# Transposes from 64-row halves, with three products and copies moved between engines

## The diff under test

Every transpose of 128 rows becomes two, of rows 0 to 63 and of rows 64 to 127, which write to the two halves (banks) of a paired PSUM tensor; the k transposes had this form already. The readers on ScalarE and VectorE take the new layout. PSUM is now four pairs instead of three pairs and two single banks, so w, b and the state move to pairs that other parts use too. The product of k with the reciprocal decays goes from GpSimd to VectorE, and the two copies of b into `kb` go from VectorE to ScalarE. The sequences ORDER, FINISH and START and the constants for the elimination steps are new. The diff, without FINISH and small consequences:

```diff
-        pair = [ctx.enter_context(nc.psum_tensor(f"pair{i}", [P, 2, 512], F32)) for i in range(3)]
-        single = [ctx.enter_context(nc.psum_tensor(f"single{i}", [P, 1, 512], F32)) for i in range(2)]
+        pair = [ctx.enter_context(nc.psum_tensor(f"pair{i}", [P, 2, 512], F32)) for i in range(4)]
...
         loaded = {n: [sem(f"loaded_{n}{i}") for i in range(NATS[n])] for n in names}
 
         ORDER = {
-            "PE": [("g", 0), ("p", 0), ("gs", 0), ("qt", 0), ("a", 9), ("w", 11), ("z", 0), ("dn", 10), ("ys", 0),
-                   ("k", 1), ("vz", 0), ("yt", 0), ("n", 9), ("st", -1), ("rr", 0), ("r", 2), ("b", 10), ("ak", 1),
-                   ("xy", 0)],
-            "ACT": [("load a0", 9), ("load w0", 11), ("rates", 2), ("load k0", 2), ("load b1", 10), ("r", 1),
-                    ("b", 9), ("p", 0), ("gs", 0), ("load b0", 10), ("qt", 0), ("load k1", 3), ("z", 0), ("w", 11),
-                    ("k", 1), ("vz", 0), ("load w1", 12), ("st", -1), ("dense", 0), ("inverse", 0), ("load a1", 10)],
-            "DVE": [("ak", 0), ("inverse", 0), ("x", -1), ("y", -1), ("scan", 10), ("a", 9), ("dense", 0), ("bk", 0),
-                    ("dn", 10), ("n", 9), ("bn", 10), ("rr", 0)],
-            "POOL": [("kn", 1), ("step", 0), ("step", 0), ("step", 0), ("stTc", -1), ("step", 0), ("total", -1),
-                     ("step", 0), ("step", 0), ("step", 0), ("step", 0), ("step", 0)],
-            "SP": [("load v1", 1), ("load v0", 1), ("system", 8), ("load r0", 2), ("solved", 1), ("load r1", 2),
-                   ("dense", -1), ("unit", 8), ("y", -1), ("inverse", 1)],
+            "PE": [("g", 0), ("p", 0), ("gs", 0), ("qt", 0), ("w", 11), ("a", 9), ("z", 0), ("k", 1), ("dn", 10),
+                   ("vz", 0), ("ys", 0), ("n", 9), ("yt", 0), ("rr", 0), ("st", -1), ("ak", 1), ("r", 2), ("xy", 0),
+                   ("b", 10)],
+            "ACT": [("load a1", 9), ("load b0", 10), ("load w0", 11), ("r", 1), ("rates", 2), ("load k0", 2),
+                    ("b", 9), ("load k1", 2), ("p", 0), ("gs", 0), ("qt", 0), ("load b1", 10), ("w", 11), ("z", 0),
+                    ("k", 1), ("vz", 0), ("load w1", 13), ("dense", -1), ("st", -1), ("inverse", 0), ("load a0", 10),
+                    ("bk", 1)],
+            "DVE": [("ak", 0), ("inverse", 0), ("x", -1), ("y", -1), ("kn", 1), ("scan", 10), ("a", 9), ("dn", 10),
+                    ("dense", -1), ("n", 9), ("rr", 0), ("bn", 10)],
+            "POOL": [("step", 0), ("step", 0), ("step", 0), ("step", 0), ("stTc", -1), ("step", 0), ("total", -1),
+                     ("step", 0), ("step", 0), ("step", 0), ("step", 0)],
+            "SP": [("dense", -2), ("load r0", 2), ("load r1", 2), ("load v1", 1), ("system", 8), ("solved", 1),
+                   ("load v0", 2), ("unit", 8), ("y", -1), ("inverse", 1)],
         }
...
         START = {
-            "PE": [("w", 3), ("n", 6), ("k", 17), ("r", 16), ("ak", 17), ("b", 5), ("dn", 4), ("a", 4)],
-            "ACT": [("load k1", 13), ("load b1", 4), ("load a1", 3), ("load w0", 1), ("load a0", 3), ("load k0", 5),
-                    ("load b0", 3), ("b", 5), ("w", 2), ("load w1", 0), ("k", 15)],
-            "DVE": [("n", 3), ("scan", 0), ("a", 2), ("step", 0), ("dn", 1), ("step", 0), ("bn", 1)],
+            "PE": [("b", 6), ("w", 3), ("n", 6), ("k", 19), ("dn", 4), ("ak", 19), ("a", 3), ("r", 18)],
+            "ACT": [("load b1", 4), ("w", 2), ("load k0", 7), ("load w0", 1), ("load w1", 1), ("load k1", 16),
+                    ("load a1", 2), ("b", 5), ("k", 16), ("load a0", 2), ("load b0", 4)],
+            "DVE": [("n", 3), ("kn", 13), ("a", 1), ("scan", 0), ("step", 0), ("dn", 1), ("step", 0), ("bn", 1)],
             "POOL": [("step", 0), ("step", 0), ("step", 0), ("step", 0), ("step", 0), ("step", 0), ("step", 0),
                      ("step", 0)],
-            "SP": [("unit", 12), ("load r0", 13), ("load r1", 11), ("system", 11)],
+            "SP": [("load r1", 17), ("unit", 12), ("load r0", 15), ("system", 11)],
         }
         START_LEN, FINISH_FROM = 20, 21
         VECTOR_STEPS, VECTOR_FROM = 19, 10
         FIRST_STEP = {0: 0, 1: 1177}
-        SOLVE_FROM, SOLVE_AT = [3, 3, 5, 5, 5, 5, 8], 8
+        SOLVE_FROM, SOLVE_AT = [3, 6, 5, 5, 5, 5, 6], 10
         OPENS = {"gs": "g", "xy": "ys"}
         MORE = {"yt": "ys"}
         READERS = {"xy": ("x", "y")}
-        BANK = {"g": 2, "p": 3, "qt": 3, "a": 1, "w": 4, "z": 0, "dn": 3, "ys": 1, "k": 2, "vz": 0, "n": 2, "st": 4,
-                "rr": 0, "r": 3, "b": 4, "ak": 2}
-        bank_of = {n: (pair + single)[at] for n, at in BANK.items()}
+        BANK = {"g": 2, "p": 3, "qt": 3, "a": 1, "w": 2, "z": 0, "dn": 3, "ys": 1, "k": 2, "vz": 0, "n": 2, "st": 3,
+                "rr": 0, "r": 3, "b": 0, "ak": 2}
+        bank_of = {n: pair[at] for n, at in BANK.items()}
         OUTS = {"qt": 2, "z": 2}
 
...
@@ -278,7 +279,7 @@
             eng.wait_ge(loaded[n][g % NATS[n]], loads_of(n, g))
 
         def by_time(ps):
-            return ps[:, 0, :].rearrange("r (p j t) -> r p j t", p=HP, j=2)
+            return ps[:, :, 0:HP * CH].rearrange("r j (p t) -> r p j t", p=HP)
 
         def of_heads(x, n):
             return x[:, :, 0:HP * CH].rearrange("r s (p d) -> r s p d", p=HP)[:, :, :, 0:n]
@@ -406,15 +407,6 @@
                 g_.tensor_tensor(stT[g % 2][:, :, :, 0:D], xsum[:, :, :, :],
                                  decay(g)[:, :, :, CH].rearrange("r p j -> r j p").unsqueeze(3)
                                  .to_broadcast([P, 2, HP, D]), ALU.mult).then_inc(stT_made, 1)
-
-            def kn_(g):
-                pool.wait_ge(out["dn"], g + 1)
-                wait_loaded(pool, "k", g)
-                ge(pool, done["xy"], g - LATE + 1)
-                twice = [x.unsqueeze(1).to_broadcast([P, 2, H, D])
-                         for x in (natural("k", g), recip(g).rearrange("t (h e) -> t h e", h=H))]
-                g_.tensor_tensor(kb[g % LATE][:, :, :, :, :].rearrange("t j p s e -> t j (p s) e")[:, :, :, 0:D],
-                                 *twice, ALU.mult).then_inc(kn_made, 1)
 
             def total_(g):
                 pool.wait_ge(inv_checked, g + 1)
...
-                    last = nc.tensor.transpose(ps[:, 0, p * P:(p + 1) * P], x[:, p, :, :].rearrange("t s e -> t (s e)"),
-                                               ident[:, :])
+                    for j in range(2):
+                        last = nc.tensor.transpose(ps[:, j, p * CH:(p + 1) * CH],
+                                                   x[rows(j), p, :, :].rearrange("t s e -> t (s e)"),
+                                                   ident[rows(j), rows(j)])
                 last.then_inc(done[n], 1)
 
             def from_input(n):
...
                         s, q = divmod(m, 2)
-                        src = vz[g % NATS["v"]][:, 0, j, s, 2 * q:2 * q + 2, :]
-                        last = nc.tensor.transpose(ps[:, j, m * P:(m + 1) * P], src.rearrange("t i e -> t (i e)"),
-                                                   ident[:, :])
+                        at = (j * HP + m) * CH
+                        for half in range(2):
+                            src = vz[g % NATS["v"]][rows(half), 0, j, s, 2 * q:2 * q + 2, :]
+                            last = nc.tensor.transpose(ps[:, half, at:at + CH], src.rearrange("t i e -> t (i e)"),
+                                                       ident[rows(half), rows(half)])
                 last.then_inc(done["vz"], 1)
 
             def dn(g):
...
                     at = (2 * p + 1) * (CH + 1) - CH + 1
-                    nc.tensor.transpose(ps[:, 0, p * P:(p + 1) * P], rates[g % RATED][:, at:at + P], ident[:, :])
-                    last = nc.tensor.transpose(ps[rows(0), 0, p * P:(p + 1) * P], decay(g)[:, p, 0, 1:CH + 1],
-                                               ident[:, :])
+                    for s in range(2):
+                        nc.tensor.transpose(ps[:, s, p * CH:(p + 1) * CH], rates[g % RATED][rows(s), at:at + P],
+                                            ident[rows(s), rows(s)])
+                    for s in range(2):
+                        last = nc.tensor.transpose(ps[rows(0), s, p * CH:(p + 1) * CH],
+                                                   decay(g)[rows(s), p, 0, 1:CH + 1], ident[rows(s), rows(s)])
                 last.then_inc(done["dn"], 1)
 
             def scores(ps, lhs, rhs, crossed):
...
                     for q in range(HP // 2):
-                        at = (2 * j + q) * P
-                        last = nc.tensor.transpose(ps[:, 0, at:at + P],
-                                                   stT[g % 2][:, j, 2 * q:2 * q + 2, :].rearrange("r i d -> r (i d)"),
-                                                   ident[:, :])
+                        at = (2 * j + q) * CH
+                        for s in range(2):
+                            src = stT[g % 2][rows(s), j, 2 * q:2 * q + 2, :]
```

(51 more changed lines are left out.)

## The computation

```python
def _attn_ref(r, k, v, w, a, b):                  # each (4, 8, 768, 40)
    B, H, S, D = r.shape
    state = np.zeros((B, H, D, D)); y = np.zeros_like(r)
    for t in range(S):
        kt, vt, rt = (k[:, :, t], v[:, :, t], r[:, :, t])
        wt, at, bt = (w[:, :, t], a[:, :, t], b[:, :, t])
        y[:, :, t] = np.einsum('bhd,bhde->bhe', rt, state)
        Sa = np.einsum('bhde,bhe->bhd', state, at)
        state_decay = state * wt[:, :, None, :] - np.einsum('bhd,bhe->bhde', Sa, bt)
        state = state_decay + np.einsum('bhd,bhe->bhde', vt, kt)
    return y

x = y.transpose(0, 2, 1, 3).reshape(3072, 320)
h = x @ w_in                                      # 320 x 2048
g = np.where(h >= 1, h, np.where(h <= -1, 0.0, (h + 1) ** 2 / 4))
x = g @ w_out                                     # 2048 x 320
h = np.maximum(np.maximum(x @ w1, x @ w2), x @ w3)   # 320 x 768 each
out = h @ w_out2                                  # 768 x 320
```

## Baseline

| | |
|---|---|
| time, median of 3 | 1035.83 us (1035.09 to 1040.76) |
| span of the profiled execution | 1034.5 us |
| TensorE matmul busy | 953.1 us (92%), 12330 instructions |
| VectorE busy | 512.3 us (50%), 705 |
| ScalarE busy | 390.0 us (38%), 719 |
| GpSimd busy | 450.6 us (44%), 629 |
| chain that ended last, by engine | PE 60%; SPq 17%; DVE 6%; issue 6%; POOL 4%; DMA 3%; ACT 2%; ACTq 2% |

### One profiled run, no edit

How to read it: one execution, slowest core, us unless ns; L and a number is a source line. 1 busy time by engine, 2 the same in 40 slices (tenths; PEclk the granted TensorE clock), 3 DMA queues, 4 the chain that set the end, 5 groups by cost and what they waited for, 6 DMA issues and landing times.

```text
span 1034.5 us, 29780 instructions
## 1 busy us (share of the span) xinstructions
PE 953.1 (92%) x12330; PEld 803.8 (78%) x12330; DVE 512.3 (50%) x705; ACT 390.0 (38%) x719; POOL 450.6 (44%) x629
## 2 busy tenths in 40 slices
PE   5647999999988888998999999999999999999998
PEld 4536878888876677776888888888888888888887
DVE  7896776677643542895243324332433243234321
ACT  2114555555554554563233323331333133324321
POOL 4585595959587960332133123321332233123311
PEclk9886999999998999999999999999999999999999
DMA  6764667675645541561000100010001000100000
GB/s 103 117 115 69 137 104 146 104 142 100 135 85 114 113 83 29 170 182 39 1 27 1 31 1 26 0 30 0 25 0 30 0 25 0 30 0 26 1 0 26
DMA packets 242915, 61.27 MB, mean 59 GB/s; under 512 B 223728, under 2 KB 238832, under 8 KB 242800
## 3 DMA queue, kind: packets, MB, share of 16 engines
q1 hardware_dynamic: 147760, 44.86, 19.5%
q10 hardware_dynamic: 95040, 14.76, 8.8%
HBM read 44.89 MB, written 14.68 MB: 58 GB/s over the span
## 4 chain that ended last, share of the span: by engine, by line
PE 60%; SPq 17%; DVE 6%; issue 6%; POOL 4%; DMA 3%; ACT 2%; ACTq 2%; DVEq 0%; POOLq 0%
PE ring L1225 22%; PE acc L1225 17%; PE ring L1235 8%; SPq L266 8%; PE acc L1291 4%; PE ring L1267 3%; SPq L349 3%; SPq L304 2%; SPq L363 2%; POOL sysX L455 2%; ACTq L269 2%; POOL prod L451 1%; PE single L488 1%; PE pair L685 1%; DVE xsum L934 1%
## 5 line engine op out<-in xcount | busy, mean ns | idle before, releaser
L1413 POOL TENSOR_TENSOR hid_lo<-sq,hid_hi 128x512 fp32r<-128x512 f32 x132 | 173.9, 1318 | 444.3 <-ACT hid_hi L1352 444.3
L451 POOL TENSOR_TENSOR prod<-sysX 128x220 f32<-128x220 f32 (+14 forms) x191 | 98.2, 514 | 70.2 <-DMA sysX<-systems 51.1
L1464 DVE TENSOR_SCALAR clip<-ring 128x512 f32<-128x512 f32 x96 | 66.1, 689 | 116.8 <-PE ring L1235 113.9
L455 POOL TENSOR_TENSOR sysX<-sysX,prod 128x220 f32<-128x220 f32 (+14 forms) x191 | 111.9, 586 | 15.0
L1352 ACT CAST hid_hi<-sq 128x512 fp32r<-128x512 f32 x132 | 82.0, 621 | 95.4 <-DVE sq L1470 73.6
L1376 ACT ACTIVATE sq<-clip 128x512 f32<-128x512 f32 x96 | 60.7, 632 | 131.5 <-DVE clip L1464 129.7
L1470 DVE SCALAR_TENSOR_TENSOR sq<-clip,sq 128x512 f32<-128x512 f32 x96 | 70.7, 736 | 60.1 <-ACT sq L1376 60.1
L1495 DVE TENSOR_TENSOR sq<-ring,clip 128x512 f32<-128x512 f32 x36 | 24.9, 692 | 120.3 <-PE ring L1235 98.0
L1225 PE MATMUL acc<-hid_hi,wout_hi 128*128 128x512 f32 x192 | 75.9, 395 | 4.8 <-POOL hid_lo L1413 4.5
L1398 ACT COPY clip<-ring 128x512 f32<-128x512 f32 x36 | 21.2, 589 | 153.6 <-PE ring L1235 153.6
L1225 PE MATMUL ring<-x_hi,win_hi 128*128 128x512 f32 x192 | 75.0, 390 | 0.8 <-DVE settled L1567 0.8
(11 more groups left out here) (167 smaller groups left out, 2162.1 us busy)
## 6 DMA issues: line engine op xcount, KB each, us to landing
nat_r<-in_r_dram SPq DMA_DIRECT2D x96, 40.0 KB, 2.9
nat_k<-in_k_dram ACTq DMA_DIRECT2D x48, 80.0 KB, 3.1
vz<-in_v_dram SPq DMA_DIRECT2D x96, 40.0 KB
xT<-yT SPq DMA_DIRECT2D x96, 40.0 KB
out_dram<-res SPq DMA_DIRECT2D x24, 160.0 KB, 1.8
inverses_T<-sysX SPq DMA_DIRECT2D x7, 512.0 KB, 4.2
nat_w<-in_w_dram ACTq DMA_DIRECT2D x44, 80.0 KB
nat_a<-in_a_dram ACTq DMA_DIRECT2D x44, 80.0 KB, 3.3
```

What stands on the lines that cost most here:

```text
L451: g_.tensor_tensor(some, X[:, 0:j, j:j + 1].to_broadcast([P, j, rest]), X[:, j:j + 1, j + 1:BLK].to_broadcast([P, j, rest]), ALU.mult)\
L455: g_.tensor_tensor(X[:, 0:j, j + 1:BLK], X[:, 0:j, j + 1:BLK], some, ALU.add)\
L1413: nc.gpsimd.tensor_tensor(hid[at % HB][1][:, :], sq[at % 2][:, :], f32(hid[at % HB][0][:, :]), ALU.subtract)\
L1464: nc.vector.tensor_scalar(clip[f % 2][:, :], ring[(f + 2) % 4][:, :], -1.0, None, ALU.max).then_inc(clipped, 1)
```

## Measured

The edit cost 3.2% of the run time.

The changed kernel takes 1070.78 us (median; 1069.02 to 1072.46) against 1038.3 us for the kernel before on the same chip: a ratio of 1.032, with a 95% interval of 1.028 to 1.036. It is 32 us slower; the forecast was 1024 us.

A forecast was written before the change was run, and what follows sets the result against it. Prediction: TensorE and SyncE's queue both full in the recurrence, SyncE's issues holding stages near 14 us; about 1 us at the start plus 2 us x 5 at the end, less bank waits, taken as 12, gives 1024 us, range 1002 to 1039.

The forecast's parts named there:

- About 1 us at the start: Opening before stage 0, where TensorE waits or SyncE has fewer issues: about 1 us to be gained.
- The strongest way to a slower kernel: Recurrence: w, b and state share banks, 0.4 us more wait a stage over 24 stages, ScalarE's copies late: 1044 us; slower 0.13.
- TensorE saves 60 us: Recurrence: half transposes at 62 ns, the k transposes' mean, save TensorE some 60 us, 2.5 us a stage.
- Little of it shows, because SyncE's issues hold the stage at 14 us: Recurrence stages: SyncE's 20 issues a stage, without a pause, keep the stage near 14 us, so little of 60 us is gained.
- The moved product and copies: Recurrence: k product leaves GpSimd, off the path, about takes the place of b's copies on VectorE; ScalarE has room for them.
- 2 us in each of 5 stages: End of the recurrence, the last six or seven stages, where TensorE waits or SyncE issues less: 2 us x 5 stages gained.

## Review

### Why the prediction was wrong

The forecast was 1024 us, 12 us faster; the kernel became 32 us slower. **The main cause is a ring in the opening.** The new START orders issue one of b's two loads on ScalarE behind its copies of w and b, and let TensorE transpose w behind b, so that each stage's load of b starts only when the last stage's b has gone through VectorE, TensorE and ScalarE. A round of the opening takes 9.8 instead of 6.0 us and stage 0 begins 24.7 us later. Moving this one load to the head of ScalarE's round brought 1070.8 us to 1053.4 us; the old START orders of TensorE, ScalarE and SyncE brought 1047.1 us. The reverse holds too: the old kernel with this load alone put behind the same copies rose from 1038.3 to 1055.4 us, while one round earlier, where the ring spans two rounds, it stayed at 1036.9 us.

Point by point:

- *"About 1 us at the start" to be gained.* This is the step that failed. The sum took the opening as 1 us shorter and gave the new START lists no cost of their own; nothing in it follows them entry by entry. The term was +24.7 us, larger than everything else in the sum. The diff and the page before held what was needed: which load stands behind which copy, and 3.1 us for ScalarE's loads of k, as large as those of b, to land. Without the ring the forecast would still have missed: 1047.1 us instead of 1024.
- *The strongest way to a slower kernel was bank sharing, 1044 us.* The mechanism is real, but small and not the cause. The old kernel with the four pairs of banks alone took 1043.5 us, ratio 1.005, with TensorE waiting 1 us a stage for a bank; with halves as well, 1047.5 us; and with b's transposes moved to the end of TensorE's stage the wait and the loss were gone (1040.5 us, ratio 1.000). The changed kernel has b in that place, and its trace shows no such wait.
- *TensorE saves 60 us.* Its transposes saved 34 us: decays 10 instead of 27, z and v 7 instead of 4, the other five 18 instead of 28, and k cost 2 more. I priced a half transpose by the k rows' mean, but k's own group was not steady either (11.9 us before, 13.6 after).
- *Little of it shows, because SyncE's issues hold the stage at 14 us.* That little shows was right: the stages 0 to 14 take 14.04 us before and 14.25 after, no more apart than single profiles of like kernels. The reason was wrong, so this step came right by luck. With the r loads left out of the changed kernel (with the old START) SyncE waited 42 us in 190 and the stage stayed at 14.01 us. A queue that never waits is no proof that others wait for it. The same kernel with GpSimd's elimination cut by nearly half its busy time, or with ScalarE's b and k loads left out, kept 14.1 to 14.3 us; with r, b and k loads left out it was 13.8 us, and the whole time 1029.3 us.
- *Where TensorE's saving went.* From 100 to 300 us TensorE is busy 188.7 us in the old kernel and 174.9 us in the changed one with the old START. Pauses in which it waits for nothing the profile shows grew from 4.5 to 13.6 us, so busy time and pauses together fell only from 193 to 188.5 us of 200. The granted clock over the same stretch also fell from 1.00 to 0.97, and to 0.94 in the changed kernel itself. That these two eat the saving is argued from the sums; no run removed them. Nor did a run test whether TensorE, with such pauses counted in, is what holds the stage: with b's and k's loads left out it waited for others only 6.1 of 200 us, in the kernel before 6.8, but with r's loads left out 13 us, each time at a stage of 14 us.
- *In the opening the halves do help, by how much depends on the rest.* In the changed kernel with the old START, putting 128-row transposes back cost 16 us (1047.1 to 1062.8 us), with stage 0 17.6 us later, at a granted clock of 0.6. In the old kernel with the four pairs, halves in the place of 128-row transposes brought stage 0 only 2.2 us earlier.
- *The moved product and copies.* The k product took 38.1 us on GpSimd and takes 23.1 on VectorE; b's copies took 24.3 us on VectorE and take 21.9 on ScalarE. An even exchange for VectorE, as forecast.
- *2 us in each of 5 stages to be gained at the end.* This term failed too: stages 14 to 20 take 2.0 us more, within the scatter, and the last ones 4.8 us more. The old FINISH in the changed kernel with the old START gave 1045.7 against 1047.1 us, within the intervals. In that kernel the step from stage 20 to 21 takes 20.1 us against 13.9 in the old one, and VectorE's k product waits 9.1 us for its load there. With b's and k's loads left out from stage 2 on the step was 14.2 us and the time 1039.5 us. So late loads of k are the likeliest rest of the loss; this is not shown, since leaving out loads (those of r) made the old kernel 8 us faster as well.

Of the loss, 24 us are shown to come from the new START orders, 17 of them from the place of the one load. About 8 us (ratio 1.008) remain with the old START, 1.006 with the old FINISH too, and their cause stays open, as does what holds a stage at 14 us. No version beat the kernel before with the whole computation: the best were 0.998 (0.996 to 1.000) and 1.000.

### What to carry to other kernels

When a diff reorders static sequences, follow the fill phase for rings first: take each load, ask what its engine waits for in front of it, and whether that waits for the load before. A transfer's latency inside such a ring is paid once a round (here 9.5 us instead of 6), while the same entry one round earlier is free. An engine or queue without idle time is not yet the bottleneck; take work from it and see whether the stage moves, and do not give that work to an in-order engine whose copies others wait for (r's loads on ScalarE cost 34 us in the old kernel and 49 in the changed one).

### What the runs showed of the hardware that I had not expected

**Two half transposes took less time than one whole.** From the timelines at a granted clock of 1.00, TensorE's transposes of z and v, in the kernel before (eight of 128 rows) and, in the second fence, in the changed one (sixteen of 64 rows, and eight of w):

```profile
209.26 1.09 PE L523 MATMUL pair<-ident,vz 128*128 128x128 f32 x8
```

```profile
202.59 0.46 PE L481 MATMUL pair<-ident,nat_w 64*128 64x64 f32 x8
...
206.60 0.71 PE L519 MATMUL pair<-ident,vz 64*128 64x64 f32 x16
...
217.53 0.69 PE L481 MATMUL pair<-ident,nat_w 64*128 64x64 f32 x8
```

Sixteen halves take 0.71 us where eight whole ones take 1.09. The Trainium skill, page "TensorEngine Tiling (Array Packing)", section "Gotcha 1: PSUM Pressure", says that different row tiles write to different PSUM banks and cannot use the same bank at once. All kernels here with halves write the two halves to two banks, as the first part has it; no run here tried one bank, so none tests either part.

**The clock.** The last line above is the same group of w in the next stage, 0.69 instead of 0.46 us. In the window view of that stretch the granted clock is 0.52, near the 1.2 GHz level; TensorE had stood still for 1.04 of the 2.6 us before it:

```profile
214.90:217.50 2.60, 1.56 (x74) 1.26 (x66) 2.12 (x2) 1.31 (x5) 2.52 (x3) 1.00 0.71 112
217.50:221.00 3.50, 3.50 (x79) 3.24 (x76) 0.69 (x1) 2.51 (x6) 3.19 (x6) 0.52 0.57 102
```

From 100 to 300 us the kernels with halves in which SyncE issues r's loads had a mean granted clock of 0.94 to 0.97; those with 128-row transposes had 0.98 to 1.00, but 0.94 with the new ORDER and FINISH. The Trainium skill, page "TensorE: Matmul & The Clock Gate", section "Part 4: PE-mode transpose", says that transposes do not count as activity for the clock in the way that matmuls do. No run here separates that from idle time. In the opening of the changed kernel the column reads 1.00 although w's group takes 0.66 us there, the slow value: a clock of 1.00 beside a mostly idle TensorE should be checked against the length of a known group.

**Pauses that come with more instructions.** TensorE's idle time put down to "issue" in 100 to 300 us was 2.5 to 5.0 us in the five kernels with 128-row transposes and all loads on their old engines, and 8.8 to 20.1 us in twelve with halves. One with halves had 1.7 us, the one in which ScalarE issues r's loads and a stage takes 17 us. They fall inside groups of equal, independent matmuls, for example the last two of 32 in the changed kernel:

```profile
203.43 0.69 PE L628 MATMUL pair<-G,invT 64*64 64x64 f32 x30
205.30 0.32 PE L628 MATMUL pair<-G,invT 64*64 64x64 f32 x2 [1.18 <-issue]
```

The halves add 36 transposes, each with its weight load, to a stage. Less DMA traffic did not shorten the pauses (with the r, b and k loads left out they were 15.3 us, at a DMA share of 0.47 instead of 0.65, where all loads together had 13.6). What they are is open.

**Issuing a transfer takes the issuing engine's time.** With the four r loads of a stage on ScalarE, their issue took 3.7 us and its copies stood still for 3.3 us; the changed kernel with the old START rose from 1047.1 to 1095.6 us, the old kernel from 1038.4 to 1072.2 us. With GpSimd as the issuer it was 1060.6 us against 1048.4 us with SyncE issuing.
